# Scores of an mLSTM with a channel mixer: single float32 copies of q and k, heads in pairs on two 64-row halves, in place of three stacked rounded copies

## The chip, the cores and the metric

The kernel runs on one NeuronCore of a Trainium2 chip. The metric is device time in microseconds (us), the median of the runs shown. Engines are named as the profile names them: PE is TensorE (its weight loads are shown apart as PEld), DVE is VectorE, ACT is ScalarE, POOL is GpSimd; SP only issues DMAs.

## What is computed

An mLSTM recurrence over 768 steps for 4 batches of 8 heads with 40 channels each, gated and normalised, and then a channel mixer over the 320 joined channels:

```python
for t in range(S):
    m_new = np.maximum(f_gate[:, :, t] + m, i_gate[:, :, t])
    f_stab = np.exp(f_gate[:, :, t] + m - m_new)
    i_stab = np.exp(i_gate[:, :, t] - m_new)
    C = f_stab * C + i_stab * np.einsum('bhd,bhe->bhde', vt, kt)
    n = f_stab * n + i_stab * kt
    h_tilde = np.einsum('bhde,bhe->bhd', C, qt)
    nq = np.einsum('bhd,bhd->bh', n, qt)
    y[:, :, t] = sigmoid(o_gate[:, :, t]) * h_tilde / np.maximum(np.abs(nq), 1.0)
...
u = x + (x.transpose(0, 2, 1) @ U @ V).transpose(0, 2, 1)
return u + np.maximum(u @ w_ch1, 0.0) @ w_ch2
```

All inputs and the output are float32. The kernel works on chunks of 128 steps: inside a chunk it computes `scores = k . q` for every head, weights them by the decay, and multiplies by v; what comes from earlier chunks enters through a state of 40 x 41 for each head.

## The kernel before

One batch has 6 chunks (`NC`), and there are 4 batches. A chunk's work goes through these steps, each spread over the engines that have a part in it: `split` (rounds q and k), `scores` (PE, and the exponentials of the decay on ACT), `weigh` (DVE: scores times decay), `values` (PE), `update`, `inter` and the state (PE, ACT, POOL), `combine` and `finish` (DVE, POOL). The mixer of a batch is made of `z`, `mix`, `turn`, `up` and `down` steps. Every engine runs its own list, written by the same three functions: `first_steps` (batch 0 alone, with the loading and splitting of the mixer's weights), `steady_steps` (the chunks of batch b, with the mixer of batch b-1 dealt out between them), and `last_steps` (the mixer of batch 3 alone). So the program has five stages: first, three steady, last. The order inside a stage is fixed; engines meet at semaphores. `steady_steps` is a hardware loop (`Fori`) over batches 1 and 2 on SP, POOL, ACT and DVE, and over batches 1 to 3 on PE; the rest is written out.

The scores before the change. The host stacks q and k three times on 3 x 40 = 120 rows (`stacked`). SP loads a chunk of each, 120 rows x 1024 values, into `q_raw` and `k_raw` (two buffers, `load_raw`, lines 365 to 368; the next load waits in `reload_raw`, line 397, until the split has read the buffer). ACT writes rounded values with a sign for each third of the rows (`split_high`, line 601), DVE the remainder (`split_low`, line 959), both into `q_parts` and `k_parts`, which are float32r. One matmul of 120 rows then gives the sum of three products for a head, of nearly full float32 accuracy (`scores`, lines 695 to 707):

```python
for i in range(HALF):
    hd = h * HALF + i
    last = pe.matmul(ps_scores[h][:, i * P:(i + 1) * P], k_parts[:, c % 2, hd], q_parts[:, c % 2, hd],
                     start=True, stop=True)
```

A chunk's scores are two steps of four heads, each step into a PSUM bank of its own.

Other lines that the prediction speaks of: the values (line 717, float32, 41 columns), the state's products (lines 727 and 738, float32, 123 and 82 columns), z (line 755, float32, 320 columns), `up` (lines 787 to 792, float32r, 384 columns) and `down` (lines 807 to 809, float32r, 320 columns). A float32 matmul shows in the trace as two weight loads and two matmul records, a float32r one as one of each. `g_max` is a row of gate sums broadcast to 128 partitions (512 KB a chunk, two buffers; `reload_g`, line 361, waits for ACT's exponentials), masked by POOL (line 487). POOL also scales by the output gate (line 527) and splits the up weights (line 534). DVE's `h_lo` (line 983) is the remainder of the mixer's hidden values, `finish` is line 951.

## Time and profile before

| | |
|---|---|
| median of 3 runs | 425.0 us (423.71 to 425.75) |
| profiled execution: span from first to last instruction | 423.3 us |
| profiled execution: its own time | not given apart from its span; the median of the runs is 1.7 us above that span |
| busy, share of the span | PE 87%, PEld 84%, DVE 59%, ACT 47%, POOL 35% |
| DMA | 61.34 MB, mean 145 GB/s |
| first stage | 0 to 87.4 us |
| three steady stages | 87.4 to 178.3, 266.4 and 354.9 us |
| last stage | 354.9 to 423.3 us |

The stages are cut where z (line 755) begins on PE. Busy time of PE counts the modelled length of each record, and the records of successive matmuls overlap: how long a group of matmuls holds the engine is read from start to start.

### The profile page before, as it was taken

Reading aid. Unit: us, or ns where it says so; the run is one execution under the profiler, and the core shown is the slowest. Engines: PE = TensorE matmul, PEld = TensorE weight load, DVE = VectorE, ACT = ScalarE, POOL = GpSimd, SP = SyncE. Lnnn points to the kernel's source line nnn. Section 1 sums busy time; section 2 is a strip of 40 time slices with the busy share of each in tenths; the row PEclk is TensorE's granted clock in tenths of the full one; section 3 lists DMA queues with packets and bytes.
Section 4 is the critical chain, followed back from the end, with each engine's and each line's share of the span. In section 5 each row is a group of like instructions: output and inputs, shape, how many; then the busy total and the mean of one; then the engine's idle time right before and its main releaser. Section 6 shows DMA issues by size and latency. Waiting matters only on the chain.

```text
span 423.3 us, 7083 instructions
## 1 busy us (share of the span) xinstructions
PE 368.0 (87%) x2338; PEld 354.5 (84%) x2338; DVE 250.9 (59%) x413; ACT 198.6 (47%) x425; POOL 148.9 (35%) x135
## 2 busy tenths in 40 slices
PE   0385777478899999988999999899999999899997
PEld 0375767458899999878999999698999997799997
DVE  7555878947767376558664775567756533532330
ACT  3577565815564764147564752444728420231210
POOL 0315999521536263303542551233444400000000
PEclk9999999999999999999999999989999999999999
DMA  7999999951776655634767347518522000000001
GB/s 183 285 274 291 299 300 299 268 150 50 205 193 179 188 144 154 175 103 127 185 194 232 91 132 212 154 28 231 176 80 66 1 15 33 0 2 31 17 0 46
DMA packets 29595, 61.34 MB, mean 145 GB/s; under 512 B 4142, under 2 KB 19782, under 8 KB 29574
## 3 DMA queue, kind: packets, MB, share of 16 engines
q1 hardware_dynamic: 29574, 61.09, 51.2%
q8 instruction: 9, 0.15, 0.2%
q14 instruction: 12, 0.10, 0.1%
HBM read 57.05 MB, written 4.03 MB: 144 GB/s over the span
## 4 chain that ended last, share of the span: by engine, by line
PE 59%; DVE 11%; DMA 10%; issue 9%; POOL 5%; ACT 4%; SPq 2%; DVEq 0%; ACTq 0%; POOLq 0%
PE ps_intra L717 7%; PE ps_mlp L807 7%; PE ps_mlp L809 6%; PE ps_mlp L808 6%; PE ps_mlp L787 6%; PE ps_mlp L788 5%; PE ps_mlp L789 5%; DMA g_max<-gate_rows 4%; PE ps_mlp L755 4%; DMA v_sb<-v_rows 3%; PE ps_mlp L792 3%; PE ps_mlp L791 3%; DMA k_raw<-k_stack 3%; DVE x_sb L951 2%; POOL o_sb L527 2%
## 5 line engine op out<-in xcount | busy, mean ns | idle before, releaser
L983 DVE SCALAR_TENSOR_TENSOR h_lo<-ps_mlp,h_hi 128x384 fp32r<-128x384 f32 x80 | 43.6, 550 | 57.3 <-ACT h_hi L619 57.2
L619 ACT ACTIVATE h_hi<-ps_mlp 128x384 fp32r<-128x384 f32 x80 | 39.2, 489 | 78.3 <-PE ps_mlp L792 78.0
L807 PE MATMUL ps_mlp<-w_down_hi,h_hi 128*128 128x320 f32 x240 | 75.5, 315 | 0.4 <-DVE ut_lo L978 0.4
L808 PE MATMUL ps_mlp<-w_down_lo,h_hi 128*128 128x320 f32 x240 | 74.1, 309 | 0.0
L809 PE MATMUL ps_mlp<-w_down_hi,h_lo 128*128 128x320 f32 x240 | 74.1, 309 | 0.0
L590 ACT ACTIVATE probs<-g_max,gate_cols 128x128 f32<-128x128 f32 x192 | 59.4, 391 | 14.0 <-PE ps_intra L717 7.3
L717 PE MATMUL ps_intra<-v_sb,probs 128*128 128x41 f32 x384 | 57.8, 314 | 5.4 <-DVE probs L920 3.6
L717 PEld LDWEIGHTS ps_intra<-v_sb,probs 128*128 128x128 f32 x384 | 55.9, 228 | 6.4 <-DVE probs L920 4.4
L787 PE MATMUL ps_mlp<-ut_hi,w_up_hi 128*128 128x384 f32 x160 | 56.4, 353 | 3.5 <-DVE h_lo L983 3.3
L527 POOL TENSOR_TENSOR o_sb<-o_sb,den 128x320 f32<-128x320 f32 x24 | 27.3, 1138 | 82.1 <-DVE den L943 64.5
L788 PE MATMUL ps_mlp<-ut_lo,w_up_hi 128*128 128x384 f32 x160 | 54.2, 339 | 0.0
L789 PE MATMUL ps_mlp<-ut_hi,w_up_lo 128*128 128x384 f32 x160 | 54.2, 339 | 0.0
L807 PEld LDWEIGHTS ps_mlp<-w_down_hi,h_hi 128*128 128x128 f32 x240 | 45.2, 188 | 0.6 <-DVE ut_lo L978 0.6
L808 PEld LDWEIGHTS ps_mlp<-w_down_lo,h_hi 128*128 128x128 f32 x240 | 45.2, 188 | 0.0
L809 PEld LDWEIGHTS ps_mlp<-w_down_hi,h_lo 128*128 128x128 f32 x240 | 45.1, 188 | 0.0
L601 ACT ACTIVATE q_parts<-q_raw,signs 120x1024 fp32r<-120x1024 f32 x24 | 27.5, 1145 | 34.6 <-PE ps_scores L705 30.8
L487 POOL TENSOR_SCALAR_AFFINE_SELECT g_max<-g_max 128x1024 f32<-128x1024 f32 x24 | 37.5, 1566 | 15.4 <-DMA g_max<-gate_rows 15.4
L993 DVE TENSOR_TENSOR out_sb<-ps_mlp,u_rows 128x320 f32<-128x320 f32 x24 | 11.8, 490 | 48.8 <-PE ps_mlp L809 46.0
L920 DVE TENSOR_TENSOR probs<-ps_scores,probs 128x512 f32<-128x512 f32 x48 | 32.6, 680 | 9.6 <-ACT probs L590 5.0
L959 DVE SCALAR_TENSOR_TENSOR k_parts<-k_raw,signs,k_parts 120x1024 fp32r<-120x1024 f32 x24 | 37.1, 1548 | 1.7 <-ACT k_parts L601 1.7
L959 DVE SCALAR_TENSOR_TENSOR q_parts<-q_raw,signs,q_parts 120x1024 fp32r<-120x1024 f32 x24 | 31.8, 1325 | 10.5 <-ACT q_parts L601 10.5
L705 PE MATMUL ps_scores<-q_parts,k_parts 120*128 120x128 f32 x192 | 33.5, 308 | 2.7 <-DVE probs L920 2.7
(83 smaller groups left out, 620.4 us busy)
## 6 DMA issues: line engine op xcount, KB each, us to landing
g_max<-gate_rows SPq DMA_DIRECT2D x24, 512.0 KB, 5.4
q_raw<-q_stack SPq DMA_DIRECT2D x24, 480.0 KB, 4.8
k_raw<-k_stack SPq DMA_DIRECT2D x24, 480.0 KB, 5.7
q_all<-q_heads SPq DMA_DIRECT2D x24, 180.0 KB, 3.4
v_sb<-v_rows SPq DMA_DIRECT2D x24, 164.0 KB, 3.7
k_sb<-k_rows SPq DMA_DIRECT2D x24, 160.0 KB, 3.4
o_sb<-o_rows SPq DMA_DIRECT2D x24, 160.0 KB, 4.2
out<-out_sb SPq DMA_DIRECT2D x24, 160.0 KB, 2.1
```

What stands on the lines that cost most here:

```text
L487: pool.affine_select(out=g, in_=g, compare_op=ALU.is_ge, fill=MOST, base=0, pattern=[[0, H], [1, P]], channel_multiplier=-1).then_inc(g_ma ...
L590: last = act.activation(probs[:, hd], g_max[:, c % GRING, hd], ACT.Exp, scale=-1.0, bias=gate_cols[:, 2 * NC + c, bass.ds(b * H + hd, 1)])
L619: act.activation(out_ap, in_ap, func).then_inc(mlp_hi, 1)
L717: last = pe.matmul(ps_intra[:, hd * DV:(hd + 1) * DV], probs[:, hd], v_sb[:, c % RING, hd], start=True, stop=True)
L787: pe.matmul(o, w_up_hi[:, k, ms], ut_hi[:, k], start=(k == 0), stop=False)
L788: pe.matmul(o, w_up_hi[:, k, ms], ut_lo[:, k], start=False, stop=False)
L789: pe.matmul(o, w_up_lo[:, k, ms], ut_hi[:, k], start=False, stop=False)
L807: pe.matmul(o, h_hi[:, m, ts], w_down_hi[:, m], start=(m == 0), stop=False)
L808: pe.matmul(o, h_hi[:, m, ts], w_down_lo[:, m], start=False, stop=False)
L809: last = pe.matmul(o, h_lo[:, m, ts], w_down_hi[:, m], start=False, stop=(m == NM - 1))
L959: dve.scalar_tensor_tensor(out=tile, in0=raw[:, c % 2].rearrange("p h t -> p (h t)"), scalar=signs[:, 2 * i + 1:2 * i + 2], in1=tile.bitca ...
L983: dve.scalar_tensor_tensor(out=h_lo[:, m], in0=bank(use, BT), scalar=0.0, in1=h_hi[:, m].bitcast(F32), op0=ALU.max, op1=ALU.subtract).then ...
```

## The change

The host lays out q and k once, as float32, with heads 0 to 3 on one half and heads 4 to 7 on the other (`paired`). SP loads them into `qk_sb`, rows 0 to 39 and rows 64 to 103, in two DMAs of 160 KB for a chunk, with three buffers instead of two. There is no split: PE multiplies the float32 values directly. Head i of the first half and head i of the second stand next to each other in PE's program; they lie in different 64-row halves of the array and write different PSUM banks. All eight heads of a chunk are one step now. ACT's exponentials, which were part of the `scores` steps, become steps of their own (`decay`), which keep the places that the two `scores` steps had in the steady stages. The buffers, the `signs` table and their semaphores go; the loads' reuse waits for the scores instead of the split. All loops over batches are written out. The diff, cut to what matters (semaphore declarations, calls and the remaining loops are left out):

```diff
@@ -51,8 +51,8 @@
-COPIES = 3
-STACK = COPIES * D
+TILE_ROWS = 64
+PAIRED = TILE_ROWS + D
@@ -103,20 +103,18 @@
-    steps = [("z",), ("scores", 0, 0), ("scores", 0, 1), *mixes, ("update", 0), ("weigh", 0, 0), *turns,
+    steps = [("z",), ("decay", 0, 0), ("decay", 0, 1), ("scores", 0), *mixes, ("update", 0), ("weigh", 0, 0), *turns,
              ("weigh", 0, 1), ("values", 0, 0), *later_mixes, ("values", 0, 1), *next(left),
-             ("combine", 0), ("split", 2, 0), *next(left), ("finish", 0), ("split", 2, 1), *next(left)]
+             ("combine", 0), *next(left), ("finish", 0), *next(left)]
     for c in range(1, NC):
-        steps += [("scores", c, 0), *next(left), ("weigh", c, 0), *next(left), ("scores", c, 1), *next(left),
-                  ("weigh", c, 1)]
-        steps.append(("split", c + 2, 0))
+        steps += [("decay", c, 0), ("scores", c), *next(left), ("weigh", c, 0), *next(left), ("decay", c, 1),
+                  *next(left), ("weigh", c, 1)]
         if c == OGRP:
             steps += [("open", 1), ("open", 2)]
...
-        steps.append(("split", c + 2, 1))
         steps += [*next(left), ("finish", c), *next(left)]
@@ -125,18 +123,19 @@
-    steps = [("split", 0, 0), ("split", 0, 1), ("split", 1, 0), ("split", 1, 1), ("scores", 0, 0), ("scores", 0, 1),
-             ("weigh", 0, 0)]
+    steps = [("scores", 0), ("decay", 0, 0), ("decay", 0, 1), ("weigh", 0, 0)]
     for c in range(NC):
-        steps += [("weigh", c, 1), ("split", c + 2, 0), ("split", c + 2, 1)]
+        steps.append(("weigh", c, 1))
         if c < NC - 1:
-            steps += [("update", c), ("scores", c + 1, 0)]
+            steps += [("update", c), ("scores", c + 1)]
         steps.append(("values", c, 0))
+        if c < NC - 1:
+            steps.append(("decay", c + 1, 0))
         if c > 0:
             steps.append(("finish", c - 1))
+        steps.append(("values", c, 1))
         if c < NC - 1:
-            steps.append(("scores", c + 1, 1))
-        steps.append(("values", c, 1))
+            steps.append(("decay", c + 1, 1))
         if c > 0:
             steps.append(("inter", c))
         if c + 1 < NC:
@@ -197,12 +196,7 @@
-        q_raw = sb("q_raw", [STACK, 2, H, P])
-        k_raw = sb("k_raw", [STACK, 2, H, P])
-        q_parts = sb("q_parts", [STACK, 2, H, P], F32R)
-        k_parts = sb("k_parts", [STACK, 2, H, P], F32R)
-
-        signs = sb("signs", [STACK, 4])
+        qk_sb = sb("qk_sb", [PAIRED, RING, 2, HALF, P])
@@ -362,10 +353,10 @@
-            def load_raw(b, c, i):
-                raw, stack = ((q_raw, q_stack), (k_raw, k_stack))[i]
-                sp.dma_start(raw[:, c % 2], stack[bass.ds(b * NC + c, 1)].rearrange("a p h t -> p (a h) t")
-                             ).then_inc(raw_in[i][c % 2], 16)
+            def load_qk(b, c):
+                for h in range(2):
+                    sp.dma_start(qk_sb[h * TILE_ROWS:h * TILE_ROWS + D, c % RING],
+                                 qk_pairs[b * NC + c, h]).then_inc(qk_in[c % RING], 16)
 
...
-            def reload_raw(b, c, i):
-
-                sp.wait_ge(qk_split, b * (2 * NC) + 2 * c + i + 1)
-                if at_chunk(b, c + 2):
-                    load_raw(*at_chunk(b, c + 2), i)
+            def reload_qk(b, c):
+
+                if at_chunk(b, c + RING):
+                    for h in range(2):
+                        sp.wait_ge(scored[h], b * NC + c + 1)
+                    load_qk(*at_chunk(b, c + RING))
...
             def run(steps, ab, mb):
                 for kind, *a in steps:
-                    if kind == "split" and at_chunk(ab, a[0]):
-                        reload_raw(*at_chunk(ab, a[0]), a[1])
-                    elif kind == "scores" and a[1] == 1:
+                    if kind == "scores":
+                        reload_qk(ab, *a)
+                    elif kind == "decay" and a[1] == 1:
                         reload_g(ab, a[0])
                     elif kind == "finish":
...
             load(0, 1)
+            for c in range(NC):
+                load_o(0, c)
+            for b in range(1, B):
+                store_g(b)
+            load_qk(0, 2)
+            load(0, 2)
             for kind, *a in first_steps():
...
-                if kind == "split":
-                    reload_raw(*at_chunk(0, a[0]), a[1])
-                    if a == [0, 1]:
-                        for c in range(NC):
-                            load_o(0, c)
-                        for b in range(1, B):
-                            store_g(b)
-                        load(0, 2)
-                elif kind == "scores" and a[1] == 1:
+                if kind == "scores":
+                    reload_qk(0, *a)
+                elif kind == "decay" and a[1] == 1:
                     reload_g(0, a[0])
                 elif kind == "weigh" and a[1] == 0:
                     load_weights(a[0])
                 elif kind == "finish":
                     reload(0, a[0])
-            with sp.Fori(1, B - 1) as b:
+            for b in range(1, B):
...
                 run(steady_steps(), b, b - 1)
-            run(steady_steps(), B - 1, B - 2)
...
-            def split_high(b, c, i):
-
-                raw, parts_ = ((q_raw, q_parts), (k_raw, k_parts))[i]
-                act.wait_ge(raw_in[i][c % 2], b * (8 * NC) + 16 * (c // 2 + 1))
-                if not (first(b) and c < 2):
-
-                    act.wait_ge(scored, b * (2 * NC) + 2 * c - 2)
-                act.activation(parts_[:, c % 2].rearrange("p h t -> p (h t)"),
-                               raw[:, c % 2].rearrange("p h t -> p (h t)"), ACT.Copy,
-                               scale=signs[:, 2 * i:2 * i + 1]).then_inc(qk_high, 1)
...
-                    if kind == "scores":
+                    if kind == "decay":
                         exp_decay(ab, *a)
-                    elif kind == "split" and at_chunk(ab, a[0]):
-                        split_high(*at_chunk(ab, a[0]), a[1])
...
-            def scores(b, c, h):
-                n = 2 * c + h
-                if not (first(b) and n < 2):
-
-                    pe.wait_ge(weighed, b * (2 * NC) + n - 1)
-                if h == 0:
-
-                    pe.wait_ge(qk_split, b * (2 * NC) + 2 * c + 2)
+            def scores(b, c):
+
+                if not (first(b) and c == 0):
+                    pe.wait_ge(weighed, b * (2 * NC) + 2 * c)
+                pe.wait_ge(qk_in[c % RING], (b * (NC // RING) + c // RING + 1) * 32)
                 for i in range(HALF):
-                    hd = h * HALF + i
-                    last = pe.matmul(ps_scores[h][:, i * P:(i + 1) * P], k_parts[:, c % 2, hd], q_parts[:, c % 2, hd],
-                                     start=True, stop=True)
-                last.then_inc(scored, 1)
+                    for h in range(2):
+                        rows = slice(h * TILE_ROWS, h * TILE_ROWS + D)
+                        last = pe.matmul(ps_scores[h][:, i * P:(i + 1) * P], qk_sb[rows, c % RING, 1, i],
+                                         qk_sb[rows, c % RING, 0, i], start=True, stop=True)
+                        if i == HALF - 1:
+                            last.then_inc(scored[h], 1)
...
-            with pe.Fori(1, B) as b:
+            for b in range(1, B):
                 run(steady_steps(), b, b - 1)
...
-                dve.wait_ge(scored, b * (2 * NC) + n + 1)
+                dve.wait_ge(scored[h], b * NC + c + 1)
...
-            def split_low(b, c, i):
-
-                raw, parts_ = ((q_raw, q_parts), (k_raw, k_parts))[i]
-                dve.wait_ge(qk_high, b * (2 * NC) + 2 * c + i + 1)
-                tile = parts_[:, c % 2].rearrange("p h t -> p (h t)")
-                dve.scalar_tensor_tensor(out=tile, in0=raw[:, c % 2].rearrange("p h t -> p (h t)"),
-                                         scalar=signs[:, 2 * i + 1:2 * i + 2], in1=tile.bitcast(F32),
-                                         op0=ALU.mult, op1=ALU.subtract).then_inc(qk_split, 1)
...
-    def stacked(a):
-
-        a = a.reshape(B, H, NC, P, D).transpose(0, 2, 4, 1, 3)
-        return np.ascontiguousarray(np.tile(a, (1, 1, COPIES, 1, 1))).reshape(B * NC, STACK, H, P)
+    def paired(*arrays):
+
+        a = np.stack([x.reshape(B, 2, HALF, NC, P, D).transpose(0, 3, 1, 5, 2, 4) for x in arrays], 4)
+        return np.ascontiguousarray(a).reshape(B * NC, 2, D, len(arrays), HALF, P)
```

How the instructions stand before and after the change, at three places.

PE in the first stage, chunk 1: before, the two halves of the next chunk's scores stand between the two halves of this chunk's values.

```order
L738 MATMUL ps_update<-wv,k_sb 120x123 x2
L738 MATMUL ps_update<-wv,k_sb 80x82
L705 MATMUL ps_scores<-q_parts,k_parts 128x128 x4
L717 MATMUL ps_intra<-v_sb,probs 128x41 x4
L705 MATMUL ps_scores<-q_parts,k_parts 128x128 x4
L717 MATMUL ps_intra<-v_sb,probs 128x41 x4
L727 MATMUL ps_inter<-state,q_all 128x123 x2
L727 MATMUL ps_inter<-state,q_all 128x82
```

```order
L708 MATMUL ps_update<-wv,k_sb 120x123 x2
L708 MATMUL ps_update<-wv,k_sb 80x82
L674 MATMUL ps_scores<-qk_sb 128x128 x8
L687 MATMUL ps_intra<-v_sb,probs 128x41 x8
L697 MATMUL ps_inter<-state,q_all 128x123 x2
L697 MATMUL ps_inter<-state,q_all 128x82
```

All eight score matmuls now stand ahead of both halves of the values; each of them is float32. In the steady stages the eight stand together in the same way, at the place of the first four.

DVE at the beginning of a steady stage, from the end of `combine` of chunk 0 on (`den` is the normaliser, `h_lo` the mixer's remainder that PE's next `up` waits for); before:

```order
L943 RECIPROCAL den<-den 128x8
L957 REGISTER_ALU
L959 SCALAR_TENSOR_TENSOR q_parts<-q_raw,signs,q_parts 120x1024
L982 REGISTER_ALU
L983 SCALAR_TENSOR_TENSOR h_lo<-ps_mlp,h_hi 128x384
L951 TENSOR_TENSOR x_sb<-y_sb,o_sb 128x320
L957 REGISTER_ALU
L959 SCALAR_TENSOR_TENSOR k_parts<-k_raw,signs,k_parts 120x1024
L982 REGISTER_ALU
L983 SCALAR_TENSOR_TENSOR h_lo<-ps_mlp,h_hi 128x384
```

```order
L911 TENSOR_SCALAR den<-den 128x8
L913 RECIPROCAL den<-den 128x8
L944 SCALAR_TENSOR_TENSOR h_lo<-ps_mlp,h_hi 128x384
L921 TENSOR_TENSOR x_sb<-y_sb,o_sb 128x320
L944 SCALAR_TENSOR_TENSOR h_lo<-ps_mlp,h_hi 128x384 x2
```

Both splits are gone from between the `h_lo` of successive mixer steps, and so are the register instructions of the loop.

SP in the first stage, from the loads after the first decay rows on; before:

```order
L367 DMA q_raw<-q_stack 120x1024
L367 DMA k_raw<-k_stack 120x1024
L356 DMA g_max<-gate_rows 128x1024
L385 DMA scratch<-w_up 128x1280
L367 DMA q_raw<-q_stack 120x1024
L367 DMA k_raw<-k_stack 120x1024
L349 DMA q_all<-q_heads 120x384
```

```order
L358 DMA qk_sb<-qk_pairs 40x1024 x2
L347 DMA g_max<-gate_rows 128x1024
L376 DMA scratch<-w_up 128x1280
L358 DMA qk_sb<-qk_pairs 40x1024 x2
L340 DMA q_all<-q_heads 120x384
L341 DMA k_sb<-k_rows 128x320
L342 DMA v_sb<-v_rows 128x328
```

The number of DMAs is the same; two loads of 120 rows x 1024 are two of 40 rows x 1024.

## Rows read from the trace of the kernel before

**Rows 1.** The page: span, and busy time of each engine.

```profile
span 423.3 us, 7083 instructions
PE 368.0 (87%) x2338; PEld 354.5 (84%) x2338; DVE 250.9 (59%) x413; ACT 198.6 (47%) x425; POOL 148.9 (35%) x135
```

**Rows 2.** Busy time by stage: stretch, its length, busy us of each engine, clock, DMA.

```profile
0.00:87.40 87.40, 47.82 (x222) 45.91 (x223) 64.04 (x82) 52.36 (x97) 51.02 (x48) 1.00 0.98 274
...
178.30:266.40 88.10, 84.65 (x581) 82.04 (x581) 57.00 (x99) 46.04 (x102) 33.82 (x31) 1.00 0.57 159
...
354.90:423.30 68.40, 62.18 (x377) 59.06 (x375) 20.83 (x40) 12.99 (x27) 0.00 (x0) 1.00 0.05 17
```

**Rows 3.** DMA view of 0 to 88 us: GB/s in 40 slices, and issues.

```profile
GB/s 32 153 272 230 254 236 246 384 282 248 222 299 328 277 237 343 337 223 264 406 237 219 310 355 386 214 251 268 398 347 237 235 302 390 266 241 260 286 212 254
DMA packets 10879, 24.07 MB, mean 274 GB/s; under 512 B 2057, under 2 KB 6490, under 8 KB 10874
...
q_raw<-q_stack SPq DMA_DIRECT2D x10, 480.0 KB, 10.3
k_raw<-k_stack SPq DMA_DIRECT2D x10, 480.0 KB, 11.1
```

**Rows 4.** Busy time by stage of line 959 alone (DVE splits), first stage.

```profile
0.00:87.40 87.40, 24.19 (x16) 1.00 0.98 274
```

**Rows 5.** POOL's first mask in order of time; who waited for whom: total us, times, longest.

```profile
16.94 3.01 POOL L487 TENSOR_SCALAR_AFFINE_SELECT g_max<-g_max 128x1024 f32<-128x1024 f32 x2 [15.45 <-DMA g_max<-gate_rows]
...
POOL o_sb L527 <- DMA g_max<-gate_rows: 17.6, 4, 5.3
```

**Rows 6.** PE in order of time, 200 to 214 us: start, length, line, records.

```profile
200.50 0.77 PE L738 MATMUL ps_update<-wv,k_sb 128*120 128x123 f32 x6
201.10 1.92 PE L717 MATMUL ps_intra<-v_sb,probs 128*128 128x41 f32 x16
202.85 0.42 PE L787 MATMUL ps_mlp<-ut_hi,w_up_hi 128*128 128x384 f32 x1
...
208.31 0.34 PE L792 MATMUL ps_mlp<-ut_rest,w_up_lo 128*128 128x384 f32 x1
208.48 0.56 PE L705 MATMUL ps_scores<-q_parts,k_parts 120*128 120x128 f32 x4
208.88 0.36 PE L807 MATMUL ps_mlp<-w_down_hi,h_hi 128*128 128x320 f32 x1
209.08 0.31 PE L808 MATMUL ps_mlp<-w_down_lo,h_hi 128*128 128x320 f32 x1
209.22 0.31 PE L809 MATMUL ps_mlp<-w_down_hi,h_lo 128*128 128x320 f32 x1
```

**Rows 7.** PE's weight loads (PEld) in order of time, near 209 us.

```profile
208.93 0.19 PEld L808 LDWEIGHTS ps_mlp<-w_down_lo,h_hi 128*128 128x128 f32 x1
209.08 0.19 PEld L809 LDWEIGHTS ps_mlp<-w_down_hi,h_lo 128*128 128x128 f32 x1
```

**Rows 8.** PE in order of time at the gates, where 32-row matmuls precede scores.

```profile
13.08 0.63 PE L692 MATMUL ps_update<-u_rows 32*120 32x48 f32 x2 [0.33 <-DVE u_rows L885]
13.64 1.97 PE L705 MATMUL ps_scores<-q_parts,k_parts 120*128 120x128 f32 x8
```

**Rows 9.** DVE, then PE, in order of time near 286 us.

```profile
285.72 1.75 DVE L959 SCALAR_TENSOR_TENSOR k_parts<-k_raw,signs,k_parts 120x1024 fp32r<-120x1024 f32 x1
287.39 1.01 DVE L983 SCALAR_TENSOR_TENSOR h_lo<-ps_mlp,h_hi 128x384 fp32r<-128x384 f32 x2
...
287.99 0.44 PE L787 MATMUL ps_mlp<-ut_hi,w_up_hi 128*128 128x384 f32 x1 [1.01 <-DVE h_lo L983]
```

**Rows 10.** PE's waits from 87 us on: total us, times, longest.

```profile
PE ps_mlp L787 <- DVE h_lo L983: 3.3, 3, 1.1
```

**Rows 11.** Chain that ended last, 176 to 179 us, over the loop's boundary.

```profile
178.16 0.12 issue
178.29 0.80 PE ps_mlp L755 x2
```

More of the change, by code:

```diff
@@ L266, in mlstm_channel_mix @@
         g_masked = sem("g_masked")
-        scored = sem("scored")
+        scored = [sem(f"scored{h}") for h in range(2)]
         decay_exp = sem("decay_exp")
@@ L284, in mlstm_channel_mix @@
         fresh_made = sem("fresh_made")
[L285 to L287 removed]
+        qk_in = [sem(f"qk_in{i}") for i in range(RING)]
         kept = sem("kept")
@@ L445, in _ @@
             store_g(0)
-            for i in range(2):
-                load_raw(0, 1, i)
+            load_qk(0, 1)
             sp.wait_ge(rows_out[0], 16)
@@ L537, in run @@
                 for kind, *a in steps:
-                    if kind == "scores" and a[1] == 0 and a[0] < NC - 1:
+                    if kind == "scores" and a[0] < NC - 1:
                         weigh_v(ab, a[0])
@@ L563, in _ @@
             run(first_steps(), 0)
-            with pool.Fori(1, B - 1) as b:
+            for b in range(1, B):
                 run(steady_steps(), b)
-            run(steady_steps(), B - 1)
         @blk_.scalar
@@ L577, in exp_table @@
             def exp_table(half):
-                act.activation(table[:, half:half + 1], signs[:, 0:1], ACT.Exp)
+                act.activation(table[:, half:half + 1], ident[0:BH, 0:1], ACT.Exp)
             def exp_decay(b, c, h):
@@ L665, in _ @@
             act.wait_ge(cols_made, 1)
-            run(first_steps()[2:], 0, None)
-            with act.Fori(1, B - 1) as b:
+            run(first_steps(), 0, None)
+            for b in range(1, B):
                 run(steady_steps(), b, b - 1)
-            run(steady_steps(), B - 1, B - 2)
             run(last_steps(), None, B - 1)
@@ L839, in _ @@
             pe.wait_ge(up_split, UP_PIECES)
-            with pe.Fori(1, B) as b:
+            for b in range(1, B):
                 run(steady_steps(), b, b - 1)
@@ L1002, in run @@
                         finish(ab, *a)
-                    elif kind == "split" and at_chunk(ab, a[0]):
-                        split_low(*at_chunk(ab, a[0]), a[1])
                     elif kind == "mix_parts":
@@ L1023, in _ @@
             g_columns()
-            dve.wait_ge(signs_arrived, 16)
-            split_low(0, 0, 0)
-            split_low(0, 0, 1)
             choose_ends()
             gate_columns()
-            run(first_steps()[2:], 0, None)
-            with dve.Fori(1, B - 1) as b:
+            run(first_steps(), 0, None)
+            for b in range(1, B):
                 run(steady_steps(), b, b - 1)
-            run(steady_steps(), B - 1, B - 2)
             run(last_steps(), None, B - 1)
```

24 lines of the change are left out of this document (5 added, 19 removed).

## The prediction

> **What bounds the kernel now.** I read the page first, then busy time by stage, then the DMA view of the first stage, and the two timelines of PE and DVE where a term needed a price. The page alone [rows 1] would mislead: PE at 87% of the span is an average over stages with different limits. By stage [rows 2] it comes apart. In the first stage, 87.4 us, PE is busy for 48 us and DVE, ACT and POOL for 51 to 64, but the DMA engines for 98% of the time: this stage waits for data. In a steady stage PE is busy for 84.65 of 88.1 us and nothing else for more than 57: PE bounds it. The last stage has no scores in it. So the same change is priced in two currencies: bytes in the first stage, PE time in the three steady ones. What it takes from DVE and ACT counts only where PE waits for them.
>
> The clock column of rows 2 says 1.00 in the first stage too, though PE's records there last about twice as long as later: eight score records take 1.97 us at 13.6 us, four take 0.56 us at 208 us [rows 6, 8]. I take these durations as they stand and price the first stage from its own rows.
>
> **First stage: bytes.** The window 0 to 88 us moves 24.07 MB, of which the stacked copies are 20 loads of 480 KB, 9.8 MB [rows 3]. The new loads are 160 KB, two for a chunk; with three buffers the chunks 0 to 8 are asked for by then, 18 loads, 2.9 MB. 6.9 MB go. At the window's mean of 274 GB/s that is 25 us of a queue that is always full, at its best slice, 406 GB/s, 17 us [rows 3]. Something else is late next, so I check the engines. The 16 splits on DVE go, 24.19 us [rows 4], leaving DVE 40 us; PE has 40 us to spare. POOL has 51 us of work and starts on it at 16.9 us, when the first gate rows have landed [rows 2, 5]: with no waits it would be done at 68, and not all waits will go. Its waits for later gate rows are 17.6 us in four pieces [rows 5], which is what a shorter queue can give back. Both ways of counting meet near 18, so I take **18 us less**. The ends: 25 if POOL gets faster without the splits next to it, 9 if half of these waits is replaced by others. One candidate stands in the new order: both halves of the values now follow all eight scores of the next chunk, and those wait for the second `weigh` of this chunk. That adds half a chunk's scores, 4 records at 1.97/8 = 0.25 us, 1 us, to five chunks; PE has the room, and the end of 9 has it covered.
>
> **Steady stages: the waits that go.** DVE's `h_lo` at 287.39 us stands behind the k split of 1.75 us, and PE waits 1.01 us for it; there are three such waits, 3.3 us [rows 9, 10], one in each stage. A split of 1.75 us ahead of a wait of 1.1 us: all of it goes, unless POOL's scaling ahead of `finish` is late instead. **3 us less**, between 0 and 3.3. The rest of the DVE and ACT time that goes lies beside PE work and counts nothing.
>
> **Steady stages: the scores.** Before, four score records hold PE from 208.48 to 208.88, and the second matmul behind them starts 0.20 us after the first, where 0.14 is normal [rows 6]: 0.46 us for a step, 0.92 for a chunk. After, a chunk has eight float32 matmuls, 16 records. A float32 record costs 109 ns even with 41 columns (16 in 1.75 us, 201.10 to 202.85), and 100 ns on the mean of records with up to 123 columns (6 in 0.60 us) [rows 6], so 109 ns with 128. What no row shows is two records side by side in two halves. The bounds: fully side by side, eight times 100 ns, 0.80; one after another, 16 x 109 ns = 1.74. In the program's order (first half twice, second half twice) at most two neighbours can share the time, and the first record of a chunk and the last stand alone: 9 x 109 ns = 0.98. I take this, since PE's rows show it working on successive instructions at once: a weight load of 0.19 us begins at 208.93 and the next already at 209.08 [rows 7]. That is 0.06 more than before for each of 18 chunks, **1.1 us more**; the ends are 2.2 less and 14.8 more, and the upper one is a rival below.
>
> **Changing the form of the array.** Every chunk now goes from matmuls on 128 rows to matmuls on 64 and back: 36 changes in the steady stages. Upper bound: PE drains and starts afresh. A record of 0.34 us hides 0.17 of it behind the next [rows 6] and a weight load takes 0.19 [rows 7], so 0.36 us a change, 13 us in all. Nearest row: at the gates two records of 32-row form take 0.56 us until the 128-row scores begin [rows 8]; at 0.25 each that leaves 0.06 for the change, 0.03 at the later pace, 1 us in all. I take 0.15, the middle but nearer to the one row with such a change: **5.4 us more**. The Trainium skill, page TensorEngine Tiling (Array Packing), section Key Properties, says that changing the tiling mode drains TensorE, and gives no price; by that rule the 13 us would be paid, and row 8 alone speaks for less.
>
> **At no cost.** The loops: at the boundary of the steady stages PE starts 0.12 us after the value it waits for [rows 11], so a branch costs nothing to speak of now, and the first and last stages are written out already without a gap to show for it. SP issues as many DMAs as before; its new wait, for the scores, ends before the wait for the exponentials that follows it in its queue, so no gate row is held back.
>
> **The sum.** -18 - 3 + 1.1 + 5.4 = -14.5 us. The profiled execution spans 423.3 us, so 408.8; the median of the runs is 1.7 us above that span, and with the same distance the time is **410.5 us**. By its own bounds this case reaches from 400 to 420.
>
> **Rivals.** *The halves take turns.* The records of the two halves run one after another: the change does not do what it says. For: no row shows two matmuls in the array at one time, and 109 ns for a 41-column record says that a weight load sets the pace, which two halves might share. Against: rows 7. Price: 1.74 - 0.98 = 0.76 us on 18 chunks, 13.7 us, and 2 us in the first stage: 426.2 us, about as before.
>
> *Each change of half costs like a change of form* (slower). The place is the same, between neighbouring matmuls of a chunk: seven changes of half at 0.15 us on top of the 1.74. 2.79 us a chunk is 1.87 more than before, 34 us in 18 chunks: 410.5 - 1.1 + 34 + 2 = 445 us. It decides from the point where a chunk's scores cost over 0.92 + (18 + 3 - 5.4)/18 = 1.79 us: beyond that the kernel is slower than before whatever the first stage gives. For it: rows 8 has a cost at a change. Against: the halves are the same form.
>
> *PE drains in full at every change of form.* 13 us instead of 5.4: 418.1 us. This is the rule of the page named above.
>
> *The first stage has its bound elsewhere.* The DMA queue empties, but the chain of scores, values, exponentials and POOL takes over after 9 us: 419.5 us. For it: POOL's 51 us in one row of dependent steps.
>
> **How the numbers follow.** Chances: forecast 0.50, halves in turn 0.22, change of half 0.08, full drain 0.08, first stage bound elsewhere 0.12. A measurement of this kernel can tell about 0.5%, 2.1 us, from no change. Faster: the forecast, nearly all of the drain and first-stage cases, and a fifth of halves in turn, whose price has some 5 us of play: 0.72. The same: 0.12, nearly all from halves in turn. Slower: a third of that case and the change of half: 0.16. The range 400 to 430 takes in the forecast's own range, both middle rivals and most of halves in turn; outside are the change of half and a first stage at its best end with free changes of form.
>
> **What would show it.** The first stage's end (z of batch 0 on PE) at 69 us, with DMA no longer full; a steady stage of 89 to 90 us; eight score matmuls from first start to the next line's start in about 1 us, records of the two halves overlapping; the wait of `up` for `h_lo` at the beginning of each stage gone. The forecast is wrong in its PE part if that stretch is near 1.7 us or more, and in its first part if z starts after 78.

## The result, and the profile after

The changed kernel takes **420.75 us** (median of four runs, 419.60 to 421.62) against 425.38 for the kernel before beside it: a ratio of 0.988, interval 0.984 to 0.992. It is faster, by 4.6 us where 14.5 were forecast. The profiled execution spans 419.8 us. Busy time by stage (stretch, length, busy us of PE, PEld, DVE, ACT and POOL, clock, DMA share, GB/s) answers to [rows 2]:

```profile
0.00:81.20 81.20, 49.58 (x271) 46.32 (x271) 39.38 (x66) 35.68 (x81) 42.93 (x48) 1.00 0.71 215
81.20:171.80 90.60, 89.29 (x629) 83.96 (x630) 44.00 (x88) 36.41 (x93) 27.03 (x31) 1.00 0.37 112
171.80:259.80 88.00, 86.88 (x630) 82.48 (x629) 42.03 (x86) 36.39 (x93) 26.98 (x31) 1.00 0.37 117
259.80:349.00 89.20, 88.19 (x631) 84.10 (x630) 40.06 (x86) 32.94 (x89) 24.35 (x28) 0.98 0.25 76
349.00:419.80 70.80, 65.53 (x377) 61.99 (x375) 20.93 (x40) 13.09 (x27) 0.00 (x0) 0.95 0.05 17
```

The first stage ends at 81.2 us instead of 87.4: 6.2 us less, not 18. The three steady stages last 267.8 us together where they lasted 267.3 before (z of the last stage begins there at 354.75 us): 0.4 more, not 3.5. The last stage is 2.3 us longer in this execution, whose clock row reads 0.66 on the mean from 354 to 364 us; in two of the other runs the mean clock is 0.996, as in the one of before, and their spans are 417.8 and 418.6.

The DMA engines are no longer what the first stage waits for. The DMA view of 0 to 88 us, beside [rows 3]:

```profile
DMA  1781539999897999999978952969667510600610
...
DMA packets 9600, 17.98 MB, mean 204 GB/s; under 512 B 1882, under 2 KB 6890, under 8 KB 9594
```

6.1 MB fewer, and in the second half of the window the busy share falls to 0.5 and less in one slice after another: the bytes went as forecast, and the time didn't follow. What holds the stage now is seen in its timeline from 28 to 40 us (start, us, engine, line, operation; in brackets the idle time before and what ended it):

```profile
28.44 2.08 PE L674 MATMUL ps_scores<-qk_sb 40*128 40x128 f32 x16 [0.58 <-DVE probs L890]
...
30.45 3.63 PE L687 MATMUL ps_intra<-v_sb,probs 128*128 128x41 f32 x16
...
33.86 0.69 DVE L890 TENSOR_TENSOR probs<-ps_scores,probs 128x512 f32<-128x512 f32 x1 [1.73 <-ACT probs L577]
33.88 1.55 PE L697 MATMUL ps_inter<-state,q_all 120*128 120x123 f32 x6
...
35.57 0.50 DVE L900 TENSOR_TENSOR y_sb<-ps_inter,gate_cols 128x328 f32<-128x328 f32 x1 [1.02 <-PE ps_inter L697]
36.11 0.50 DVE L904 TENSOR_TENSOR y_sb<-ps_intra,y_sb 128x328 f32<-128x328 f32 x1
36.64 0.63 DVE L908 SCALAR_TENSOR_TENSOR den<-y_sb 128x8 f32<-128x8 f32 x1
...
37.63 0.65 DVE L890 TENSOR_TENSOR probs<-ps_scores,probs 128x512 f32<-128x512 f32 x1
...
38.34 2.08 PE L674 MATMUL ps_scores<-qk_sb 40*128 40x128 f32 x16 [1.74 <-DVE probs L890]
```

This is a ring. PE's scores of chunk c+1 stand ahead of the values and the inter product of chunk c in PE's queue; DVE's `combine` of chunk c waits for that inter product; the second `weigh` of chunk c+1 stands behind that `combine` in DVE's queue; and the scores of chunk c+2 wait for both weighings of c+1. 2.01 (scores) + 3.43 (values) + 1.69 (inter, and on to DVE) + 2.06 (combine) + 0.71 (weigh) = 9.9 us from scores to scores, and no transfer and no full engine is in it. The next round is 12.8 us (38.34 to 51.18), since DVE's split of v_hl, 2.76 us at 47.64, stands in the same place; the one behind it, to 61.07, is 9.9 again. Before the change these three rounds took 12.6, 10.4 and 12.7 us (first halves of the scores at 30.48, 43.03, 53.47 and 66.19).

The waits show the trade (PE's: us in total, times, longest; the first from 0 to 81 us, the second in the steady stages, where its one wait is in the first):

```profile
PE ps_scores L674 <- DVE probs L890: 8.8, 4, 4.7
...
PE ps_mlp L757 <- DVE h_lo L944: 0.3, 1, 0.3
```

The second answers to [rows 10]: 3.3 us in three stages are 0.3 in one. The scores in a steady stage, PE in order of time, beside [rows 6]:

```profile
186.38 0.34 PE L761 MATMUL ps_mlp<-ut_rest,w_up_hi 128*128 128x384 f32 x1
186.55 0.34 PE L762 MATMUL ps_mlp<-ut_rest,w_up_lo 128*128 128x384 f32 x1
186.82 1.16 PE L674 MATMUL ps_scores<-qk_sb 40*128 40x128 f32 x16
187.91 0.45 PE L757 MATMUL ps_mlp<-ut_hi,w_up_hi 128*128 128x384 f32 x1
188.20 0.34 PE L758 MATMUL ps_mlp<-ut_lo,w_up_hi 128*128 128x384 f32 x1
```

Records of this kind follow each other by 0.17 to 0.18 us. The scores begin 0.27 behind the last of them, take 1.09 to the next line's start, and its second record comes 0.29 behind its first: 0.10 + 1.09 + 0.11 = 1.30 us a chunk. That the records of the two halves overlap can't be read from this merged line; e2 is for that.

### The profile page after: what moved, and what is told of

The parts are those of the page before. It is cut to its first block, busy times and chain, and to the rows that moved or that the text cites. A ratio compares the mean times of both kernels' runs of the same rounds, so it can differ in the third digit from the quotient of the medians.

```text
span 419.8 us, 6558 instructions
## 1 busy us (share of the span) xinstructions
PE 379.5 (90%) x2530; PEld 358.8 (85%) x2530; DVE 186.4 (44%) x365; ACT 154.5 (37%) x383; POOL 121.3 (29%) x135
## 4 chain that ended last, share of the span: by engine, by line
PE 79%; DVE 10%; DMA 4%; ACT 4%; issue 2%; SPq 1%; POOL 0%; DVEq 0%; POOLq 0%; ACTq 0%
PE ps_intra L687 11%; PE ps_mlp L777 8%; PE ps_mlp L779 8%; PE ps_mlp L778 8%; PE ps_mlp L757 7%; PE ps_scores L674 7%; PE ps_mlp L758 6%; PE ps_mlp L759 6%; PE ps_mlp L725 4%; PE ps_inter L697 4%; PE ps_mlp L761 3%; PE ps_mlp L762 3%; PE ps_update L708 2%; PE ps_mlp L744 2%; DMA block<-block_in 2%
## 5 line engine op out<-in xcount | busy, mean ns | idle before, releaser
L944 DVE SCALAR_TENSOR_TENSOR h_lo<-ps_mlp,h_hi 128x384 fp32r<-128x384 f32 x80 | 43.7, 548 | 77.5 <-ACT h_hi L595 77.5
L515 POOL TENSOR_TENSOR o_sb<-o_sb,den 128x320 f32<-128x320 f32 x24 | 18.6, 776 | 87.4 <-DVE den L913 84.7
L954 DVE TENSOR_TENSOR out_sb<-ps_mlp,u_rows 128x320 f32<-128x320 f32 x24 | 11.8, 492 | 69.6 <-PE ps_mlp L779 69.6
L674 PE MATMUL ps_scores<-qk_sb 40*128 40x128 f32 x384 | 33.4, 323 | 8.8 <-DVE probs L890 8.8
L674 PEld LDWEIGHTS ps_scores<-qk_sb 40*128 40x128 f32 x384 | 28.2, 221 | 14.6 <-DVE probs L890 9.6
L490 POOL TENSOR_TENSOR state<-state,keep 120x369 f32<-120x369 f32 x16 | 12.8, 800 | 75.8 <-PE ps_inter L697 75.8
L757 PEld LDWEIGHTS ps_mlp<-ut_hi,w_up_hi 128*128 128x128 f32 x160 | 30.9, 193 | 2.1 <-DVE h_lo L944 1.1
L475 POOL TENSOR_SCALAR_AFFINE_SELECT g_max<-g_max 128x1024 f32<-128x1024 f32 x24 | 27.5, 1145 | 14.8 <-DMA g_max<-gate_rows 14.8
```

The costliest lines, as they stand in the source:

```text
L674: last = pe.matmul(ps_scores[h][:, i * P:(i + 1) * P], qk_sb[rows, c % RING, 1, i], qk_sb[rows, c % RING, 0, i], start=True, stop=True)
L757: pe.matmul(o, w_up_hi[:, k, ms], ut_hi[:, k], start=(k == 0), stop=False)
L944: dve.scalar_tensor_tensor(out=h_lo[:, m], in0=bank(use, BT), scalar=0.0, in1=h_hi[:, m].bitcast(F32), op0=ALU.max, op1=ALU.subtract).then ...
```

## The experiments

All times are medians; each ratio is to the kernel before on the same chip, with its 95% interval.

**e1: open the ring.** The second weighing of the next chunk goes ahead of `combine` on DVE, in the first stage alone.

```diff
-    steps = [..., ("decay", 0, 1), ("weigh", 0, 0)]
+    steps = [..., ("decay", 0, 1), ("weigh", 0, 0), ("weigh", 0, 1)]
     for c in range(NC):
-        steps.append(("weigh", c, 1))
...
-            steps.append(("weigh", c + 1, 0))
+            steps += [("weigh", c + 1, 0), ("weigh", c + 1, 1)]
```

> The changed kernel, with one move in the first stage: on DVE the second weigh of a chunk stands ahead of combine of the chunk before, not behind it. Theory 'ring': in the first stage PE's eight scores wait for the second weigh, which stands on DVE behind combine, which waits for PE's inter of the chunk before; PE's four waits for it, 8.8 us, go, z starts near 73 us instead of 81.2, and the time is 412 to 413 us. Theory 'bytes': the first stage is still bound by its loads; z stays at 80 to 81 us and the time at 420 to 421 us. Theory 'pace': PE's slow records bound the stage as soon as the waits go, so that z comes at 76 to 78 us and the time is 415 to 418 us.

415.86 us, 0.980 [0.976, 0.985]. z starts at 74.9 instead of 81.2 us, and PE from 28 us on reads:

```profile
28.61 2.08 PE L673 MATMUL ps_scores<-qk_sb 40*128 40x128 f32 x16 [0.55 <-DVE probs L889]
30.61 3.63 PE L686 MATMUL ps_intra<-v_sb,probs 128*128 128x41 f32 x16
34.05 1.55 PE L696 MATMUL ps_inter<-state,q_all 120*128 120x123 f32 x6
35.39 1.36 PE L707 MATMUL ps_update<-wv,k_sb 128*120 128x123 f32 x6
36.68 2.08 PE L673 MATMUL ps_scores<-qk_sb 40*128 40x128 f32 x16
```

The round is 8.07 us and PE has no gap in it; the next two are 9.4 and 10.7. The ring was the bound; one step of the order was worth about as much as the whole change had brought (some 6 us of the stage in both cases; by the medians 4.9 us beside 4.6, by the ratios 3.2 beside 5.2). It is not the whole miss: the forecast had z at 87.4 - 18 = 69.4 us, so of the 11.8 us that were missing the ring accounts for 6.3. Whether PE's slow records set the rest, as the time seemed to say, e6 tries.

**e9: lengthen the ring.** On the changed kernel, the low halves of w_up are taken on DVE, between `combine` and the second weighing, instead of on POOL. That relieves POOL by 6 us in the first stage (42.9 to 36.7 us busy) and loads DVE (39.4 to 45.5).

```diff
-                    elif kind == "split_w" and a[0] < UP_PIECES:
-                        split_w(a[0])
...
-                    elif kind == "split_w" and a[0] >= UP_PIECES:
+                    elif kind == "split_w":
...
-                        dve.tensor_tensor(lo, raw, hi.bitcast(F32), ALU.subtract).then_inc(down_split, 1)
+                        dve.tensor_tensor(lo, raw, hi.bitcast(F32), ALU.subtract
+                                          ).then_inc(up_split if a[0] < UP_PIECES else down_split, 1)
```

> The changed kernel (420.8 us), its second weighings where they were; only the low halves of w_up (six differences of 128 x 640, some 1.55 us each on POOL, 9.5 us in the first stage) are taken on VectorE, behind the combinations, instead of POOL. Theory that the changed kernel's first stage is set by the ring of TensorE and VectorE through the second weighing: 420 to 422 us, or a little more, since VectorE's part of a round grows by up to 1.4 us in three rounds (421 to 424). Rival, POOL sets that stage: 412 to 416.

427.38 us, 1.006 [1.003, 1.010]: slower than the kernel before. PE, and the two differences on DVE:

```profile
29.19 2.08 PE L672 MATMUL ps_scores<-qk_sb 40*128 40x128 f32 x16 [0.58 <-DVE probs L888]
...
41.63 2.08 PE L672 MATMUL ps_scores<-qk_sb 40*128 40x128 f32 x16 [4.30 <-DVE probs L888]
...
56.86 2.08 PE L672 MATMUL ps_scores<-qk_sb 40*128 40x128 f32 x16 [7.08 <-DVE probs L888]
...
38.37 2.61 DVE L977 TENSOR_TENSOR w_up_lo<-scratch,w_up_hi 128x640 fp32r<-128x640 f32 x2
```

Rounds of 9.9 and 12.8 us became 12.4 and 15.2: 2.5 and 2.4 us longer, the time of what was put into them; the round behind them grew by 2.6 too, and z starts at 89.4 us. POOL is out as the bound of the changed kernel.

**e10: the same with the ring open** (e1 and e9 together).

> The early second weighing (e1, 415.9 us) and the low halves of w_up on VectorE. In e1 and e6 POOL works without a pause from 41 to 62 us, 6.3 us of which are these differences, and TensorE waits 2 to 3.5 us for POOL's weighted values. Theory that with the ring opened POOL sets the rest of the first stage: 4 to 7 us less, 409 to 412 us. Rival, TensorE at half pace (8.1 us a chunk) sets it by then: 1 to 3 us less, 413 to 415. Rival, VectorE's longer round sets it: 415 to 418.

**411.91 us**, 0.972 [0.965, 0.979], the fastest version but for e11, which is level with it. The edit that cost 6.6 us with the ring closed gains 4.0 with it open (by the ratios, 8 and 3.5). In the profiled executions z starts 1.7 us sooner than in e1, and the first steady stage is 1.8 us shorter; why that stage is shorter was not followed.

**e6 and e11: PE at full pace.** Multiplications that nobody reads, on e1 and on e10, in the first stage (12 more stand ahead of the first chunk).

```diff
+            def fill(n):
+                for _ in range(n):
+                    pe.matmul(ps_mlp[0][:, 0:P], ident[:, :], ident[:, :], start=True, stop=True)
...
+                    if first(ab) and kind == "update" and a[0] == 0:
+                        fill(8)
+                    elif first(ab) and (kind in ("scores", "inter") and a[0] > 0 or kind == "values" and a[1] == 0):
+                        fill(4)
```

> On e1 (415.9 us). In the first stage TensorE's records take twice what the same records take later (16 scores 2.08 against 1.09 us, 16 values 3.63 against 1.75), and with the ring of the second weighing opened they follow one another for 15 us on end at that pace. Added here, in the first stage alone: multiplications of a 128 x 128 constant by itself into a bank that nobody reads, 12 ahead of the first chunk, 8 behind its scores, 4 ahead of each later group, 8 to 12 in a chunk. Theory that the slow pace comes of too little work on TensorE and that it sets the stage: they bring the pace to the full one, a chunk's own records fall from 8.1 to some 4 us, with 2.5 us of filling; the stage loses 3 to 6 us: 410 to 413 us. Rival, the pace rises but other engines (POOL 42.7 us busy in the stage) set it by then: 415 to 416. Rival, they don't raise the pace: 12 of 0.43 us more in each of five chunks, +20 to +25: 436 to 441 us.

> e10 with the filling multiplications of e6. In e6 they brought TensorE's records to the full pace from 8 to 54 us (16 values 1.88 us) and the stage was not shorter, 78.6 against 74.9 us. If TensorE's half pace sets the stage once POOL is relieved: 2 to 4 us under e10, 406 to 410 us. If POOL and VectorE set it at either pace: level with e10 or up to 3 us over it.

e6: 418.90 us, 0.984 [0.977, 0.992]. e11: 411.83 us, 0.975 [0.966, 0.985]. In e6 the fillers double the pace, until PE waits 3.5 us for POOL and falls back; PE in order of time, then busy time by stretch, where the clock is the third number from the end:

```profile
38.56 1.88 PE L691 MATMUL ps_intra<-v_sb,probs 128*128 128x41 f32 x16
...
54.73 1.42 PE L712 MATMUL ps_update<-wv,k_sb 128*120 128x123 f32 x6 [3.52 <-POOL wv L483]
...
61.74 3.48 PE L691 MATMUL ps_intra<-v_sb,probs 128*128 128x41 f32 x16
```

```profile
20.00:54.00 34.00, 27.96 (x255) 26.27 (x253) 17.49 (x30) 20.35 (x52) 22.86 (x24) 0.95 0.95 299
54.00:78.60 24.60, 18.75 (x106) 18.18 (x106) 13.16 (x22) 9.83 (x19) 16.17 (x16) 0.64 0.42 132
```

In the round from 29.04 to 36.47 us PE's own 8.1 us became 4.2 (from start to start: scores 1.09, values 1.71, inter 0.80, update 0.63), and the fillers take 3.2 more: PE has no gap to speak of in this round either, and it lasts 7.4 us instead of 8.1. In the next two PE waits for POOL's weighted values at either pace: the update starts at 43.99 and 54.73 us, in e1 at 44.69 and 55.42, and POOL works without a pause ahead of both. There PE's pace sets nothing, and the fifth scores come at 45.65 us against 46.03. Behind them the pace is the slow one again, fillers included, and z comes at 78.6 us, 3.7 later than in e1; 418.9 us lies outside all three expected ranges. So "pace" is not what set e1's two long rounds, though its time had met that range; for the rest of the stage e6 says nothing.

e11 keeps the full pace nearly to the end of the stage, but for 52 to 55 us. z in e10 and in e11 (shortest, median and longest record in ns, first and last start in us):

```profile
L722 PE MATMUL ps_mlp<-x_sb,u_sb x12: 432/704/873, 73.2 to 78.1; 128*128 128x320 f32 x12
```

```profile
L727 PE MATMUL ps_mlp<-x_sb,u_sb x12: 432/741/871, 71.6 to 76.6; 128*128 128x320 f32 x12
```

The medians of the two are level (411.9 and 411.8, with runs of e11 from 410.5 to 416.1), but in the profiled executions the stage of e11 is 1.6 us shorter, with some 3 us of fillers in each round. So these runs don't show that PE's pace is free once POOL is relieved; what it is worth without fillers was not measured. What sets the first stage of e10 was not followed further.

**e3 and e7: the bytes back.** Two loads of 320 KB a chunk into a tile that nobody reads, on the changed kernel and on e1.

```diff
+                for h in range(2):
+                    slot = (2 * n + h) % 4
...
+                    sp.dma_start(extra[:, slot], w_up[0:80].rearrange("p k n -> p (k n)")[:, 0:H * P]
+                                 ).then_inc(extra_in[slot], 16)
```

> The changed kernel with the bytes of the stacked copies put back: two more loads of 80 rows x 4 KB for a chunk into a tile that nothing reads, 640 KB. Theory 'bytes': the loads bound the first stage before the change; with them back z starts at 85 to 88 us and the time is 425 to 428 us, near the kernel before. Theory 'ring': what bounds the first stage now is the chain over PE, DVE and ACT, and with the old bytes it takes turns with the loads: z between 81 and 85 us, 421 to 425 us.

> The early second weighing (e1, 415.9 us) and the 640 KB of extra loads in each chunk (e3, 435.6 us) together, 24.4 MB by the end of the first stage. In e3 that stage lasted 95.8 us, at 244 GB/s and a DMA share of 0.94. Theory that the bytes alone set the stage whenever they are there: the same 95 to 96 us, 434 to 436 us in all. Rival, bytes and ring add up (a late load delays a ring that then runs at its own length): z 5 to 6 us sooner, 428 to 431 us.

e3: 435.55 us, 1.028 [1.020, 1.036]. e7: 436.60 us, 1.029 [1.022, 1.037], in runs from 431.45 to 439.25. The first stages of e3 and e7, by the same columns as above:

```profile
0.00:95.80 95.80, 50.19 (x271) 46.49 (x271) 38.85 (x66) 35.80 (x81) 42.57 (x48) 1.00 0.94 244
```

```profile
0.00:94.50 94.50, 50.07 (x271) 46.47 (x271) 37.13 (x66) 35.49 (x81) 41.80 (x48) 1.00 0.93 247
```

With the bytes back the DMA engines are the bound again, and opening the ring gains 1.3 us of the stage in the profiled executions and nothing in the medians: bytes and ring don't add up. The splits are gone in both, and DVE is busy for 39 and 37 us of these stages, so what the splits took there lay beside the transfers. My size was off: I had expected the 274 GB/s of before, and the stage moved 244. Two differences are known, and neither was tried by itself: the loads have 80 rows in place of 120, and SP waits in its queue for earlier extra loads to land (8.1 us in four places of the first stage).

**e2: halves in turn.** The two loops in `scores` swapped: four heads of one half, then four of the other.

```diff
-                for i in range(HALF):
-                    for h in range(2):
+                for h in range(2):
+                    for i in range(HALF):
```

> The changed kernel with the two loops around the score matmul swapped: all four heads of the first 64-row half, then all four of the second. Theory 'side by side': in the changed kernel two records of different halves share the array, so without neighbours 16 records take 16 x 0.107 = 1.7 us instead of 1.09 for a chunk; 0.6 us on 18 chunks is 11 us, and at the slower pace of the first stage another 1.3 us on each of six chunks, 7 us: 436 to 440 us. Theory 'weight loads only': a float32 record on 64 rows is cheaper for another reason than its neighbour; the chunk stays near 1.1 us and the time near 421 us.

434.50 us, 1.025 [1.019, 1.030]. PE in order of time:

```profile
195.88 0.34 PE L762 MATMUL ps_mlp<-ut_rest,w_up_lo 128*128 128x384 f32 x1
196.15 1.71 PE L674 MATMUL ps_scores<-qk_sb 40*128 40x128 f32 x16
197.79 0.45 PE L757 MATMUL ps_mlp<-ut_hi,w_up_hi 128*128 128x384 f32 x1
198.07 0.34 PE L758 MATMUL ps_mlp<-ut_lo,w_up_hi 128*128 128x384 f32 x1
```

1.64 us for the same sixteen records that take 1.09 alternating. The gain of the two halves is real, and hangs on the order in which the heads are issued; whether it is the multiplications of the two halves that run at one time, or the weight loads of one beside the multiplications of the other, these rows don't tell apart. It is worth 13.7 us by the medians. In the profiled executions the first stage, where the scores are a part of the ring, is 6.3 us longer and the steady ones together 8.5, while the last, which has no scores, is 1.8 shorter.

**e8: price a change of form.** On e1, three of the four head pairs of chunks 1 to 5 go ahead of earlier steps of the mixer (`up`, `down`, `turn`), so that 45 more groups of scores stand between 128-row multiplications. No multiplication is added.

```diff
+    for c in range(1, NC):
+        at = steps.index(("weigh", c - 1, 1))
+        units = [i for i in range(at, steps.index(("scores", c))) if steps[i][0] in ("up", "down", "turn")]
+        for i, before in reversed(list(enumerate(units[-3:]))):
+            steps.insert(before, ("pair", c, i))
```

> On e1 (415.9 us). In the steady stages the four head pairs of chunks 1 to 5 no longer stand together: three of them go ahead of three of the multilayer steps in front, so that 15 more groups of scores a stage, 45 in all, stand between multiplications of the 128-row form. No multiplication is added. Theory that a change of form and back costs what the records of the changed kernel show (0.10 us ahead and 0.12 us behind a group): +10 us, 425 to 427 us. Rival, the change costs nothing by itself and the 0.22 us is the fill of a group that any new operand pays: 415 to 417 us. Rival, two heads alone in a group don't pair as well as eight in a row (a full 0.28 us for each pair instead of 0.14, beside the changes): +16 us, 431 to 433 us.

433.37 us, 1.020 [1.014, 1.027]: 17.5 us over e1, 0.39 for each added group; three new waits for the weighing in front, 1.6 us in all, are in it, and without them it is 0.35. The time is near the third case, 431 to 433, though its sizes for a pair (0.28 us alone, 0.14 in a row) were not: 0.42 and 1.09/4 = 0.27 were measured. PE in order of time:

```profile
197.93 0.34 PE L766 MATMUL ps_mlp<-ut_rest,w_up_lo 128*128 128x384 f32 x1
198.20 0.49 PE L678 MATMUL ps_scores<-qk_sb 40*128 40x128 f32 x4
198.62 0.44 PE L761 MATMUL ps_mlp<-ut_hi,w_up_hi 128*128 128x384 f32 x1
198.91 0.34 PE L762 MATMUL ps_mlp<-ut_lo,w_up_hi 128*128 128x384 f32 x1
```

One pair takes 0.42 us, four in a row 1.09: if a group has a fixed part and one for each pair, these two give 0.22 for a pair and 0.20 once in a group. With 0.10 ahead and 0.11 behind, a group then costs 0.41 us before its first pair counts. No third size of group was run; a lone pair takes as long as its four records would at e2's 1.64/16 = 0.10 us each, so it may as well be that it gains nothing from the two halves.

**e4 and e5: the loops.** The kernel before with its loops written out; in e5 also with the warming of the exponentials kept to the last batch.

```diff
-            with act.Fori(1, B - 1) as b:
+            for b in range(1, B):
...
-                        if isinstance(ab, int):
+                        if ab == B - 1:
                             exp_table(1)
```

> The kernel before with its loops over batches written out, nothing else changed. Theory: the loops cost nothing, since PE starts 0.12 us after the value it waits for at a stage's boundary; 425 us, within 1 us. Rival: the register instructions and the branch cost PE time in each steady stage; up to 3 us less.

> The kernel before with its loops written out took 431.0 us, 6 us over itself. Written out, a batch that is no loop variable also passes the test that warms ScalarE's exponentials, so each steady stage has four ACT_TABLE_LOADs of 1.28 us where the loop had two, and TensorE waits 2.6 us more for h_lo, twice. Here the loops are still written out, and the extra warming is kept for the last batch alone, as before. Theory that the table loads are the whole cost: 425 to 426 us, steady stages of 90.9 and 88.1 us again. Rival, the written-out instructions themselves cost (fetching them): 429 to 431 us.

e4: 431.03 us, 1.017 [1.012, 1.022], against both expectations. e5: 424.92 us, 0.998 [0.993, 1.002]. ACT's table loads in the second steady stage (groups: count, then busy us and mean ns), in e4 and in e5:

```profile
L573 ACT ACT_TABLE_LOAD x2 | 2.6, 1283 | 0.0
L577 ACT ACT_TABLE_LOAD x2 | 2.6, 1283 | 0.0
```

```profile
L573 ACT ACT_TABLE_LOAD x1 | 1.3, 1283 | 0.0
L577 ACT ACT_TABLE_LOAD x1 | 1.3, 1283 | 0.0
```

PE's waits for h_lo in all three stages, in e4 and in e5:

```profile
PE ps_mlp L784 <- DVE h_lo L980: 8.6, 5, 2.6
```

```profile
PE ps_mlp L784 <- DVE h_lo L980: 2.5, 3, 1.1
```

Written out, every batch number is a plain integer, and a test that meant "the last batch" holds for all: two more table loads in each of the first two steady stages, and 2.6 us of waiting in both. Without them no difference is left that the medians can tell: the interval reaches from 3 us less to 1 us more. The profiles say that something may be: with the splits still in place, PE's waits for x_sb, z_hl and out_sb in the steady stages are 1.6 us in e4 and in e5 where they were 3.0, that for h_lo is 2.5 in e5 where it was 3.3, and e5's steady stages last 264.4 us together instead of 267.3. The changed kernel has the additional table loads too, but its ACT has lost the splits, and PE waits 0.3 us there.

## Why the prediction was wrong

**First stage (-18, in fact -6.2).** This is the step that failed: "That adds half a chunk's scores, 4 records at 1.97/8 = 0.25 us, 1 us, to five chunks; PE has the room, and the end of 9 has it covered". I saw the new order and priced it by the work that it adds to PE. It had to be priced as a path: from the scores through PE, DVE and back to the next scores. The trace of before had the other durations (at the first stage's own pace), and the step lists show that a `combine` stands ahead of the second weighing. What the stage waits for from 28 to 61 us is three rounds of 9.9 us, one of them longer by 2.9; e1 takes that away and gains 6.3 us at z, e9 lengthens it and loses what it adds.

The 18 us themselves were propped by a row that I misread. The 17.6 us of POOL's waits [rows 5] are those of the whole execution; in the first stage of before there are 10.2, in two pieces, and the other two, 3.2 and 4.2 us, lie in steady stages:

```profile
POOL o_sb L527 <- DMA g_max<-gate_rows: 10.2, 2, 5.3
```

So the two ways of counting did not meet at 18; this one gives 10. These waits did go, and POOL's work fell from 51.0 to 42.9 us as well, the condition that I had named for my end of 25; in their place POOL waits 8.5 us for PE's inter product and 5.0 for DVE's `den`. With the ring open e1 still ends the stage 5.5 us later than the forecast's 69.4, with POOL relieved too e10 3.8 later, and what is left there stays open.

The bytes were right (6.9 MB fewer forecast, 6.1 seen in the same window), and so was the reading that they bound the stage before, by e3 and e7. My ends, 9 to 25, were worked out from engines' sums and waits, neither of which sees a ring in which no engine is full.

**`h_lo` (-3, in fact -3.0).** The size is right. Three waits that I had not counted went too, for x_sb, z_hl and out_sb, 3.0 us before and none after. Of these 6.0 us e5 loses 2.2 by the loops alone, with the splits in place, so not all of it is the splits' doing.

**Scores and changes of form (+1.1 and +5.4, in fact +6.8 together).** 1.30 against 0.92 us a chunk, 0.38 in 18 chunks. The sum was right and its parts were not: I took 0.98 for the scores and 0.30 for two changes; measured are 1.09 and 0.21, or, by e8's way of dividing, 0.88 and 0.41. With the waits, 6.8 - 6.0 = +0.8 against +0.4 measured. The Trainium skill, page TensorEngine Tiling (Array Packing), section Key Properties, says that a change of mode drains TensorE and that tiles work in parallel. The traces agree with the second, with 1.09 us against 1.64; on the first they show a cost, 0.21 us of gaps for going and coming back, where I had bounded a drain at 0.36 us each way, and not whether it is a drain.

**Loops (0).** Not refuted: the median of e5 is level with before, though its profile leaves room for up to 3 us less in the steady stages. With ACT's old load it would have been 6 us more, by e4; I had overlooked what else the written-out batch number decides.

**The rivals.** The halves don't take turns; had they, e2 says, the price would have been 13.7 us, where I gave 15.7 in all. That these are near is luck: I put 13.7 into the steady stages and 2 into the first, and measured are 8.5 and 6.3. A change of half costs nothing that 1.09 us would have room for. A full drain at 13 us, 0.72 a chunk, is out by the 0.21 and 0.41 us above. "The first stage has its bound elsewhere", at 419.5 us and 0.12, is what happened, by another mechanism than the one I named for it: not POOL, but the order on PE and DVE. That e10 comes near the forecast's 410.5 us, with two more edits, confirms nothing of the sum.

## What to carry to other kernels

When a change takes away what bounds a stage, follow the path from one round's start to the next through every queue that it passes, in the new order, and compare that length with the stage: sums of busy time don't show a ring. A wait that is to be given back in one stage is read from that stage's window, not from the whole execution. An order that was harmless under a slower bound (here a weighing behind a combination, while the loads took longer) becomes the bound itself, and the fix is often to move one step. When loops are written out, look for tests on the type of the loop's variable.

## What the runs showed of the hardware that was not expected

- The clock row can read 1.00 where PE runs at half pace. Sixteen values take 3.63 us from 30 us on in the changed kernel, under a clock row of 1.00, and 1.88 in e6 with fillers from 7 us on, under the same row; the ratio is that of the levels 1.2 and 2.4 GHz. In e6 PE had worked on fillers from 7.3 to 12.6 us when the scores at 13.7 ran at the full pace, and it had waited 3.5 us when the pace fell; that fall is in the clock row, 0.64 on the mean from 54 us on. In e1 PE works from 28.6 to 43.7 us without a gap, at half pace, and the row reads 1.00. The length of a known record is the better witness.
- PE at half pace for a whole stage cost little that these runs could win back: the two rounds of e6 in which PE waits for POOL start their updates 0.7 us sooner, and z of e11 comes 1.6 us sooner than that of e10, with the medians level. The fillers that raise the pace take up to 3.2 us of PE in a round themselves.
- One more group of half-array multiplications between 128-row ones cost 0.35 to 0.39 us in e8, without one multiplication more; the gaps at its sides show 0.21.
